# Softmax buffers, banks and instruction orders of the first four head pairs

## What was changed

In the first four pairs, softmax weights, maxima, sums and reciprocals get two buffers each, taken in turn by pair. Each of the three thirds gets semaphores of its own, so the thirds can go in any order. PSUM banks of every step are looked up by pair in tables. The zero product ahead of the pooled scores goes. The orders of all five queues are new: local thirds come ahead of the pooled one, first chunks of the feed-forward groups (`open_groups`) stand between the steps of pairs three and four, the first weight block `wa_raw` is loaded ahead of the v of pairs two to four, and its splitting stands between the steps of attention on ScalarE and GpSimd. The last pair's x is split in two halves of 288 tokens; the first four groups need the first half, and group 4 waits for the second. Waits that stood in helpers stand in the list of TensorE, and copies wait for the earlier readers of their target.

```diff
 ALONE, MIXED = "alone", "mixed"
-IN_BANKS = {ALONE: (6, 2), MIXED: (0, 2)}
-TURN_P_BANKS = {ALONE: (2, 3), MIXED: (0, 3)}
-TURN_BANKS = {ALONE: (None, 4, 5), MIXED: (None, 1, 2)}
+Q_BANK, K_BANK = (4, 0, 3, 6), (1, 2, 0, 3)
+SCORE_BANKS = ((5, 6, 0, 6), (0, 0, 1, 5), (4, 5, 5, 1))
+TURN_P_BANK = (6, 2, 4, 2)
+TURN_BANKS = (None, (3, 6, 4, 4), (1, 7, 7, 2))
+OUT_BANK = (4, 2, 0, 2)
 MOE_BANKS = (4, 5, 6, 7)
+FILL_BANK = 7
...
-    return ((4, 5), (6, 7), (6, 7), (0, 1))[u] if mode == ALONE else (1, 3)
+    return (OUT_BANK[u], OUT_BANK[u] + 1) if mode == ALONE else (1, 3)
...
-    return (3 * u + j) % 2 if mode == ALONE else j
+    return SCORE_BANKS[j][u] if mode == ALONE else j
...
-        attn = sb1("attn", [128, NQT, WIN])
-        attn_p = sb1("attn_p", [128, NPQ, POOLED])
+        attn = sb1("attn0", [128, NQT, WIN]), sb1("attn1", [128, NQT, WIN])
+        attn_p = sb1("attn_p0", [128, NPQ, POOLED]), sb1("attn_p1", [128, NPQ, POOLED])
...
+        sums = sb1("sums0", [128, NQT + NPQ, 2]), sb1("sums1", [128, NQT + NPQ, 2])
...
+        scored = [sem(f"scored{j}") for j in range(3)]
+        attn_turned = [sem(f"attn_turned{j}") for j in range(3)]
...
             load_q(0)
-            load_qk(1)
-            load_v(0)
-            load_qk(2)
-            load_v(1)
-            load_qk(3)
-            load_v(2)
-            load_v(3)
+            load_k(1)
+            load_q(1)
+            load_k(2)
+            load_v_pooled(0)
+            load_q(2)
+            load_k(3)
+            load_v_pooled(1)
+            load_q(3)
+            load_v_rows(0)
+            sp.dma_start(wa_raw[:], w_in_v[0]).then_inc(wa_loaded, 16)
+            load_v_rows(1)
+            load_v_pooled(2)
             qk_used(0)
-            load_qk(HALF_PAIRS)
-            sp.dma_start(wa_raw[:], w_in_v[0]).then_inc(wa_loaded, 16)
+            load_k(HALF_PAIRS)
+            load_v_rows(2)
+            load_v_pooled(3)
+            load_v_rows(3)
+            load_q(HALF_PAIRS)
             sp.dma_start(wb_raw[:], w_out_v[0]).then_inc(wb_loaded, 16)
             v_used(0)
             load_v(HALF_PAIRS)
...
             def score(u, j):
@@ -487,21 +531,15 @@
                 if j == 0:
                     pe.wait_ge(qTs_ready, u + 1)
                     pe.wait_ge(kTs_ready, u + 1)
-                if 3 * u + j >= 2:
-                    pe.wait_ge(exp_done, 3 * u + j - 1)
-                if j == 1:
-                    pe.wait_ge(qT_copied, u + 1)
-                    pe.wait_ge(kT_copied, u + 1)
-                if j == 0:
-
-                    nc.tensor.matmul(psum[:, bank, 0:64], zeros[:, 0:128], zeros[:, 0:64], start=True, stop=True)
                     for t in range(NPQ):
                         for h in range(2):
                             rows = slice(HD * h, HD * (h + 1))
                             last = nc.tensor.matmul(psum[QT * h:QT * (h + 1), bank, POOLED * t:POOLED * (t + 1)],
                                                     qTs[slot(u)][rows, PQ * t:PQ * t + QT], kTs[slot(u)][rows, :], start=True, stop=True)
-                    last.then_inc(scored, 1)
+                    last.then_inc(scored[0], 1)
                 else:
+                    pe.wait_ge(qT_copied, u + 1)
+                    pe.wait_ge(kT_copied, u + 1)
                     band_masks(j, bank)
                     for s in range(*SPANS[j]):
...
             def turn_attn(u, j, mode):
-                pe.wait_ge(attn_ready, 3 * u + j + 1)
+                pe.wait_ge(attn_ready[j], u + 1)
                 if j == 0:
-                    if mode == ALONE:
-                        pe.wait_ge(kT_copied, min(u + 2, HALF_PAIRS))
-                    if mode == ALONE and u > 0:
-                        pe.wait_ge(attnT_p_copied, 2 * u)
                     for kc in range(2):
                         for t in range(NPQ):
-                            last = nc.tensor.transpose(psum[0:PT, TURN_P_BANKS[mode][kc], 128 * t:128 * (t + 1)],
-                                                       attn_p[:, pooled_slot(t, mode), PT * kc:PT * (kc + 1)], ident[:])
-                    last.then_inc(attn_turned, 1)
+                            last = nc.tensor.transpose(psum[0:PT, turn_p_banks(u, mode)[kc], 128 * t:128 * (t + 1)],
+                                                       attn_p[slot(u)][:, pooled_slot(t, mode), PT * kc:PT * (kc + 1)], ident[:])
+                    last.then_inc(attn_turned[0], 1)
                     return
-                if mode == ALONE and u == 1:
-                    pe.wait_ge(out_free, j + OUT_CREDIT)
                 for i in range(SPANS[j][0] // 2, SPANS[j][1] // 2):
                     at = 128 * (i - SPANS[j][0] // 2)
-                    last = nc.tensor.transpose(psum[:, TURN_BANKS[mode][j], at:at + 128],
-                                               attn[:, 2 * i:2 * i + 2, :].rearrange("p e k -> p (e k)"), ident[:])
-                last.then_inc(attn_turned, 1)
+                    last = nc.tensor.transpose(psum[:, turn_bank(u, j, mode), at:at + 128],
+                                               attn[slot(u)][:, 2 * i:2 * i + 2, :].rearrange("p e k -> p (e k)"), ident[:])
+                last.then_inc(attn_turned[j], 1)
             def mix(u, mode):
                 banks = out_banks(u, mode)
-                if mode == ALONE and u == 1:
-                    pe.wait_ge(qT_copied, HALF_PAIRS)
-                if mode == ALONE and u == 2:
-                    pe.wait_ge(out_free, 2 * u + OUT_CREDIT)
                 pe.wait_ge(v_sum_ready, u + 1)
                 pe.wait_ge(win_loaded[held(u)], 64 * loads(u))
                 pe.wait_ge(attnT_p_copied, attnT_p_copies(u, mode))
-                pe.wait_ge(attnT_copied, 2 * u + 2)
...
+                        pe.wait_ge(x_lo_rest, 1)
                     bank_free1(w, g)
                     product(psum[:, bank, 0:N1],
...
             pe.wait_ge(zeros_set, 1)
-            fill(FILL_INPUTS, 5)
+            fill(FILL_INPUTS, FILL_BANK)
             pe.wait_ge(ident_ready, 1)
             turn_q(0)
             turn_k(0)
-            fill(FILL_SUMS, 5)
-            score(0, 0)
+            fill(FILL_SUMS, FILL_BANK)
             pe.wait_ge(band_ready, 1)
             score(0, 1)
+            score(0, 0)
             turn_k(1)
-            pe.wait_ge(qT_copied, 1)
+            score(0, 2)
+            pe.wait_ge(exp_done[1], 1)
             turn_q(1)
-            score(0, 2)
+            score(1, 2)
+            turn_k(2)
             score(1, 0)
+            pe.wait_ge(exp_done[2], 1)
+            turn_q(2)
+            pe.wait_ge(kT_copied, 3)
+            score(1, 1)
+            turn_attn(0, 2, ALONE)
+            score(2, 2)
+            turn_k(3)
+            pe.wait_ge(exp_done[0], 2)
             turn_attn(0, 0, ALONE)
-            pe.wait_ge(qT_copied, 2)
-            turn_q(2)
-            score(1, 1)
+            pe.wait_ge(attnT_copied[2], 1)
+            score(2, 1)
+            pe.wait_ge(kT_copied, 4)
             turn_attn(0, 1, ALONE)
+            pe.wait_ge(exp_done[1], 2)
+            score(2, 0)
             pe.wait_ge(attnT_p_copied, 2)
-            turn_k(2)
-            turn_attn(0, 2, ALONE)
-            score(1, 2)
+            turn_q(3)
+            mix(0, ALONE)
             turn_attn(1, 0, ALONE)
-            mix(0, ALONE)
-            pe.wait_ge(qT_copied, 3)
-            turn_q(3)
-            score(2, 0)
+            pe.wait_ge(qT_copied, 4)
+            turn_attn(1, 2, ALONE)
+            pe.wait_ge(exp_done[1], 3)
+            score(3, 2)
             turn_attn(1, 1, ALONE)
-            turn_attn(1, 2, ALONE)
-            pe.wait_ge(attnT_p_copied, 4)
-            turn_k(3)
-            score(2, 1)
-            score(2, 2)
-            mix(1, ALONE)
-            score(3, 0)
-            turn_attn(2, 0, ALONE)
+            pe.wait_ge(out_free, OUT_CREDIT + 2)
             turn_attn(2, 1, ALONE)
             score(3, 1)
-            score(3, 2)
+            pe.wait_ge(attnT_copied[1], 2)
+            score(3, 0)
+            mix(1, ALONE)
             turn_attn(2, 2, ALONE)
+            pe.wait_ge(attnT_copied[1], 3)
+            turn_attn(2, 0, ALONE)
+            pe.wait_ge(out_free, OUT_CREDIT + 4)
+            turn_k(HALF_PAIRS)
+            pe.wait_ge(attnT_copied[2], 3)
+            open_groups(0, 0, 0, 3)
+            pe.wait_ge(attnT_p_copied, 6)
+            open_groups(0, 0, 0, 1)
+            turn_attn(3, 1, ALONE)
+            pe.wait_ge(exp_done[2], 4)
+            mix(2, ALONE)
+            pe.wait_ge(kT_copied, 5)
+            turn_attn(3, 2, ALONE)
+            pe.wait_ge(exp_done[0], 4)
+            open_groups(0, 0, 0, 2)
+            pe.wait_ge(attnT_copied[1], 4)
+            open_groups(0, 0, 0, 0)
+            pe.wait_ge(attnT_copied[2], 4)
             turn_attn(3, 0, ALONE)
-            mix(2, ALONE)
-            turn_attn(3, 1, ALONE)
-            pe.wait_ge(exp_done, 3 * HALF_PAIRS)
```

(254 more changed lines are left out.)

41 lines of the change are left out of this document (16 added, 25 removed).

## The computation

```python
def _attn_ref(q, k, v) -> np.ndarray:        # q, k, v: (2, 8, 576, 64)
    B, H, S, D = q.shape
    factor = 4
    Sd = S // factor
    scale = 1.0 / np.sqrt(D)

    def sm_attn(qq, kk, vv):
        s = scale * np.matmul(qq, kk.transpose(0, 1, 3, 2))
        s = s - np.max(s, axis=-1, keepdims=True)
        a = np.exp(s)
        a = a / (np.sum(a, axis=-1, keepdims=True) + 1e-09)
        return np.matmul(a, vv)
    q_d = q.reshape(B, H, Sd, factor, D).mean(axis=3)     # k_d, v_d likewise
    ...
    out_up = np.repeat(sm_attn(q_d, k_d, v_d), factor, axis=2)
    pos = np.arange(S)
    mask = np.abs(pos[:, None] - pos[None, :]) < factor
    scores = scale * np.matmul(q, k.transpose(0, 1, 3, 2))
    scores = np.where(mask, scores, -1000000000.0)
    ...                                                   # the same softmax
    out_local = np.matmul(attn, v)
    return (out_up + out_local).astype(np.float32)

def reference(**kwargs):
    ...
    x = np.ascontiguousarray(attn_out.transpose(0, 2, 1, 3)).reshape(B * S, H * D)   # 1152 x 512
    h = x @ w_in; x = elu(h) @ w_out                      # d_ff 2048
    out = sum over 4 experts e of p[:, e] * (relu(x @ w1[e]) @ w2[e])                # 512 -> 1024 -> 512
```

## Where the time went without the edit

| | before |
|---|---|
| median of 3 runs | 636.45 us (636.2 to 636.45) |
| span of the profiled execution, from its first to its last instruction | 635.6 us |
| TensorE busy, of that span | 626.6 us (99%) |
| VectorE, ScalarE, GpSimd busy | 351.2, 285.2, 324.7 us |
| granted TensorE clock | 1.000 |
| DMA | 46.10 MB, mean 73 GB/s |

### One profiled run, no edit

How to read it: one execution, slowest core, us unless ns; L and a number is a source line. 1 busy time by engine, 2 the same in 40 slices (tenths; PEclk the granted TensorE clock), 3 DMA queues, 4 the chain that set the end, 5 groups by cost and what they waited for, 6 DMA issues and landing times.

```text
span 635.6 us, 13108 instructions
## 1 busy us (share of the span) xinstructions
PE 626.6 (99%) x4752; PEld 581.9 (92%) x4752; DVE 351.2 (55%) x790; ACT 285.2 (45%) x792; POOL 324.7 (51%) x284
## 2 busy tenths in 40 slices
PE   7899999999999999999999999999999999999998
PEld 5789999999999999999899899899889889989987
DVE  5866555655669777855355265355365355355352
ACT  4887475666658677553152152152152152142120
POOL 4785545444587999998065065164164163170110
PEclk9999999999999999999999999999999999999999
DMA  9974625141222322222011011012021021010012
GB/s 178 171 219 123 145 68 143 66 114 61 101 96 67 133 67 66 67 68 67 0 68 68 0 66 66 0 66 66 0 66 66 0 70 62 1 67 2 0 51 99
DMA packets 51635, 46.10 MB, mean 73 GB/s; under 512 B 31632, under 2 KB 34192, under 8 KB 51600
## 3 DMA queue, kind: packets, MB, share of 16 engines
q1 hardware_dynamic: 50416, 45.34, 25.2%
q10 hardware_dynamic: 1184, 0.30, 0.2%
HBM read 43.27 MB, written 2.36 MB: 72 GB/s over the span
## 4 chain that ended last, share of the span: by engine, by line
PE 94%; SPq 3%; POOL 1%; DMA 1%; issue 0%; ACT 0%; DVE 0%
PE psum L585 17%; PE psum L587 17%; PE psum L586 16%; PE psum L664 11%; PE psum L666 11%; PE psum L662 11%; PE psum L733 2%; PE psum L735 2%; PE psum L734 2%; DMA h_spare<-in_v 1%; SPq L347 1%; SPq L362 1%; SPq L351 1%; PE psum L575 1%; PE psum L568 1%; PE psum L541 1%
## 5 line engine op out<-in xcount | busy, mean ns | idle before, releaser
L1725 POOL TENSOR_TENSOR wb_lo<-wb_raw,wb_hi 128x512 fp32r<-128x512 f32 x64 | 82.0, 1294 | 181.7 <-ACT wb_hi L984 181.5
L1532 DVE SCALAR_TENSOR_TENSOR o_acc<-psum,gate_now,o_acc 128x512 f32<-128x512 f32 (+1 forms) x73 | 54.3, 743 | 125.6 <-PE psum L587 125.3
L587 PE MATMUL psum<-wb_hi,h_lo 128*128 128x512 f32 (+1 forms) x292 | 113.0, 387 | 0.0
L586 PE MATMUL psum<-wb_lo,h_hi 128*128 128x512 f32 (+1 forms) x292 | 113.0, 387 | 0.0
L585 PE MATMUL psum<-wb_hi,h_hi 128*128 128x512 f32 (+1 forms) x292 | 112.7, 386 | 0.0
L1094 ACT ACTIVATE h_hi<-psum 128x320 fp32r<-128x320 f32 (+1 forms) x128 | 52.5, 412 | 86.6 <-PE psum L666 51.8
L1725 POOL TENSOR_TENSOR wa_lo<-wa_raw,wa_hi 128x512 fp32r<-128x512 f32 x60 | 77.5, 1316 | 16.5 <-ACT wa_hi L1025 16.5
L1100 ACT COPY sums<-psum 128x256 f32<-128x256 f32 (+1 forms) x32 | 12.8, 400 | 153.8 <-PE psum L666 153.7
L666 PE MATMUL psum<-x_hi,wa_lo 128*128 128x256 f32 (+2 forms) x228 | 67.4, 296 | 0.0
L664 PE MATMUL psum<-x_lo,wa_hi 128*128 128x256 f32 (+2 forms) x228 | 67.3, 295 | 0.0
L662 PE MATMUL psum<-x_hi,wa_hi 128*128 128x256 f32 (+2 forms) x228 | 67.3, 295 | 0.0
(11 more groups left out here) (202 smaller groups left out, 1662.9 us busy)
## 6 DMA issues: line engine op xcount, KB each, us to landing
wa_raw<-in_moe_w_in SPq DMA_DIRECT2D x8, 1024.0 KB, 5.4
wb_raw<-in_moe_w_out SPq DMA_DIRECT2D x8, 1024.0 KB, 5.1
wa_raw<-in_moe_w SPq DMA_DIRECT2D x8, 1024.0 KB, 5.0
wb_raw<-in_moe_w SPq DMA_DIRECT2D x8, 1024.0 KB, 5.1
out<-o_acc SPq DMA_DIRECT2D x8, 256.0 KB, 2.0
v_win<-in_v SPq DMA_DIRECT2D x20, 80.0 KB, 3.6
q_in<-in_q SPq DMA_DIRECT2D x10, 144.0 KB, 4.6
v_in<-in_v SPq DMA_DIRECT2D x5, 288.0 KB
```

Of the source, the lines that this page charges most:

```text
L586: nc.tensor.matmul(bank_cols, w_hi(n), x_lo_(n), start=False, stop=False)
L587: last = nc.tensor.matmul(bank_cols, w_lo(n), x_hi_(n), start=False, stop=(n == chunks - 1))
L1532: nc.vector.scalar_tensor_tensor(o_acc[:, m, cols], psum[:, DOWN2_BANKS[(MT * half + m + n) % 2], cols], gate_now[:, m:m + 1], o_acc[:, m, ...
L1725: nc.gpsimd.tensor_tensor(lo[:, c, :], raw[:, c, :], hi[:, c, :].bitcast(F32), ALU.subtract).then_inc(lo_ready, 1)
```

## On the chip

The edit cost 0.69% of the run time.

The change made the kernel slower: 640.66 us (639.01 to 642.95, four runs) against 636.33 us for the kernel before in the same session, a ratio of 1.0069, 95% interval 1.0052 to 1.0085. The profiled execution took 642.95 us, the longest of the four, with a span of 641.1 us.

What follows compares the result with a forecast made beforehand. No single engine was taken to bound the first 40 us, but round trips through single buffers, two score banks and shared counters; TensorE is full behind. 636.45 - 3.0 - 0.3 + 0.5 = 633.6 us, 631.4 to 636.6 at 8 in 10.

Steps and rivals of the forecast that it cites:

- 0.3 us for the zero product: First 40 us: false busy time of the 64-column zero product before each pooled score goes; under 1 us, summed as 0.3.
- 0.5 us for the load order: First four pairs: a 1 MB weight load before the v of pairs two to four takes 3 to 6 us; 0.5 lost.
- Behind that stretch TensorE is full, so nothing there can be given back or lost.: Behind the first 40 us: TensorE is full, so each microsecond it reaches the feed-forward blocks earlier is one off the total.
- Fill about 3 us of the 4.62 us.: From 8 to 40 us: second buffers, per-pair banks and first-expert-block products fill about 3 of TensorE's 4.62 us idle.
- The feared 638.5 us by late v: Last pairs' v lands about 6 us later, queues stop, TensorE enters the blocks some 2 us later: 638.5 us; slower 0.16.

## Looking back

### Why the prediction was wrong

The prediction took 3.0 us for TensorE's idle time that the new order would fill, and 0.3 us for the zero product, off the time of before; it added 0.5 us for the load order and put the stretch behind attention at nothing.

- **The step that failed: "Behind that stretch TensorE is full, so nothing there can be given back or lost."** From 40 to 56 us TensorE idled 5.78 us in the profile after, against nothing before. The second half of the last x was put where GpSimd splits the second-layer weights (`wb_lo`). A subtraction of 128x288 with both operands in SBUF, 0.46 us when free, took 5.78 us there; TensorE waited 5.05 us for the ELU behind it and then lost 1.6 us at the 1.2 GHz clock. The third pair's subtraction, 3.56 us beside GpSimd's split of the first-layer weights (`wa_lo`), cost 1.1 us more. This collision is the main cause, and it had no term in the sum. With both GpSimd steps held until the subtractions were done, the kernel took 636.58 us (before: 636.45 us in that session) instead of 640.66 us; with the `wb_lo` step alone held it took 637.39 us. With GpSimd untouched and one operand moved to PSUM the half took 0.45 us and the kernel 638.33 us. One such subtraction added to the kernel before took 5.26 us and made it 7.2 us slower. The prediction treated orders as waits between engines, and never asked which of VectorE's instructions would now run beside which of GpSimd's.
- The Trainium skill, page "SBUF — State Buffer", section "Who interferes with whom", says that a VectorE instruction with two SBUF inputs contends with a GpSimd instruction that reads SBUF, and that one with at most one SBUF input does not (outside two-port modes). The traces agree: 5.78 us against 0.45 us for the same half, and 0.75 us for the reductions with one input.
- **The same step fails without the collision too.** With both GpSimd steps held, TensorE had finished attention, the opening groups and the first scores of pair five at 44.7 us, against 45.85 us in a usual run of the kernel before (the one with 17 more semaphores), and then waited 1.74 us for the first ELU, which stood behind four casts on ScalarE. Before, the opening groups all stood behind attention and covered the time until the first ELU; the change spent part of them earlier. Moving those casts cut the wait to 0.35 us but brought others of 0.18 and 0.62 us. So a microsecond by which TensorE came earlier was not a microsecond of the total.
- **"Fill about 3 us of the 4.62 us."** The direction held: TensorE's idle time from 8 to 40 us fell to 2.11 us. The size was off: the 4.62 us came from an execution of 635.6 us span, where 634.7 us is usual. Two kernels that differ from the one before only outside this stretch, by 17 more semaphores and by one more subtraction, had 2.86 and 3.15 us, so the new order filled 0.8 to 1.0 us, not 3. The 0.3 us for the zero product were not measured by themselves.
- **"0.5 us lost to the load order."** The profile after shows a wait of TensorE on the sum over v of 0.3 us, near that size; no run put the old load order back, so its price is not shown. The feared 638.5 us by late v did not come about; the slower outcome had another cause.

How long the held subtraction was in the three runs after without a profile is open: they took 641.90, 639.01 and 639.42 us, all at a mean clock of 0.997. The last two are no longer than runs in which the subtraction was free and only the clock fell (639.06 to 639.42 us). So the hold of over 5 us is shown for the profiled run, and how the 4.3 us of the median divide between the hold and the clock is not known.

### What to carry to other kernels

When the order of VectorE or GpSimd changes, list VectorE's instructions that read two operands from SBUF and look at what GpSimd does beside them; such an instruction can wait for a whole run of GpSimd's, not only for one. A wait on GpSimd's side, or an operand left in PSUM, removes it. Work that fills a gap early no longer covers the next latency, so an idle share before a full stretch is not a gain until the stretch behind has been followed too.

### What the runs showed of the hardware

- A waiting VectorE subtraction was not let in between GpSimd's instructions: four `wb_lo` of about 1.24 us each started while it waited, twice, and it ended 0.31 us after the last both times. But in the kernel before, a subtraction of 128x576 that began at 41.48 us beside `wa_lo` was through in 1.00 us; GpSimd's next one then took 1.82 us. What decides who goes first at such a boundary is not settled.

```profile
41.48 1.00 DVE L1345 TENSOR_TENSOR x_lo<-x_sum,x_hi 128x576 fp32r<-128x576 f32 x1 [0.74 <-ACT x_hi L974]
...
41.82 1.82 POOL L1804 TENSOR_TENSOR wa_lo<-wa_raw,wa_hi 128x512 fp32r<-128x512 f32 x1
```

- TensorE's clock fell in some runs of a kernel and not in others. Three kernels had a wait of about 1.75 us in their profiles: the mean clock was 0.997 in one of ten runs with `wb_lo` held, in none of ten with `wa_lo` held too, and in five of ten with the last x in PSUM. With the added subtraction, and a wait of 4.7 us, it was 0.995 in all four runs. The kernel before, with no such wait in its profile, had 0.997 in 8 of 48 runs. A run with the drop took about 1.8 us longer (639.06 to 639.37 against 637.24 to 637.60 us).
